# Merging narrow TensorE products into fewer bursts, and reordering the tail, in a fused attention and mixture kernel

## The edit

The attention's features of the queries reach TensorE in a transposed layout in one of two ways. Blocks below NF are transposed on TensorE and copied by ScalarE (`features_T`). The others are transposed in squares of 32 by VectorE and put in place by transfers (`feature_squares`, `features_of`). NF goes from 3 to 2. The query projections move from step 1 into the attention's step 4, and the key projections from step 9 to step 7 behind `normalised_T`. They write other banks, so their waits differ, and the order of VectorE's work follows. In the tail, dispatch starts ahead of the last block's logits, the hidden values are computed in parts of 512, 384 and 128 columns with VectorE taking the middle one, the combine products wait by groups of two blocks, and ScalarE issues the two stores of the remaining tokens.

```diff
-        NF = 3
+        NF = 2
...
         def kab_b(G):
-            return (bank[0:3] if G < NG else (bank_a, bank_b, bank_c))[G % NG]
+            return bank[G] if G < NG else psum[:, (7, 7, 6)[G % NG] * 512 + (0, AB * G3, 0)[G % NG]:][:, 0:AB * G3]
+        def ab_b(jn):
+            return bank_b if jn < NF else bank_c
...
+        H_PARTS = ((0, 512, bank[0]), (512, 896, bank[1]), (896, 1024, bank[2]))
...
-        o_b = [psum[:, n * 4 * 512:(n + 1) * 4 * 512].rearrange("p (t c) -> p t c", t=4)[:, :, 0:P] for n in range(2)]
+        def o_group(n):
+            return (n + 1) // 2
+        def o_b(n):
+            return psum[:, o_group(n) % 2 * 4 * 512:(o_group(n) % 2 + 1) * 4 * 512].rearrange("p (t c) -> p t c", t=4)\
+                [:, :, (n + 1) % 2 * P:((n + 1) % 2 + 1) * P]
...
@@ scalar, after the combine of the last columns
+            act.wait_ge(s_o_ready, OUT_ORDER.index(NB) + 1)
+            for x in range(2):
+                rows = out.rearrange("(n x s) d -> x s n d", x=2, s=S)[x, TM * P:S]
+                act.dma_start(rows, o_sb[x * SR:(x + 1) * SR, NB * HT:NT, :]).then_inc(s_out_stored, 16)
...
@@ vector, step
+                    if last_row(j, m):
+                        dve.wait_ge(s_hid_ready, i + 1)
+                        dve.wait_ge(s_out_done, i - NH + 1)
+                        dve.wait_ge(s_hh_ready, i)
+                        dve.tensor_copy(hh[m % NH][:, 0:w], hid[m % 2][:, 0:w]).then_inc(s_hh_ready, 1)
...
@@ vector, whole_block
-                    if c in (3, 6, 8) and keys_in(j):
-                        keys_T(NG * keys_in(j) + (3, 6, 8).index(c))
+                    key_c = (2, 5, 6) if first else (1, 2, 3)
+                    if c in key_c and keys_in(j):
+                        keys_T(NG * keys_in(j) + key_c.index(c))
...
-                    if c == 0 and j + 1 < NF:
-                        queries_T(j + 1)
-                    if c == (5 if j + 2 == NF else 0) and NF <= j + 2 <= NB:
+                    if c == (0 if keys_in(j) and not first else 3) and NF <= j + 2 <= NB:
                         queries_T(j + 2)
-                    step(j, c)
-                    if c == 1 and j + 1 < NF:
-                        features(j + 1)
-                    if c == (8 if j + 2 == NF else 1) and NF <= j + 2 <= NB:
-                        features(j + 2)
-                    if c == (9 if j + 2 == NF else 6 if j + 2 == NF + 1 else 2 if keys_in(j) else 3) and NF <= j + 2 <= NB:
-                        feature_squares(j + 2)
...
-                    if c == 4 and not last:
-                        attention(j + 1)
                     if c == 5 and not last:
                         mean_square(j + 1)
                     if c == 6 and not last:
                         normalised(j + 1)
+                    if c == 1 and j + 1 < NF:
+                        features(j + 1)
+                    step(j, c)
+                    if c == 5 and NF <= j + 2 <= NB:
+                        features(j + 2)
+                    if c == 8 and NF <= j + 2 <= NB:
+                        feature_squares(j + 2)
...
+                    if c == 4 and not last:
+                        attention(j + 1)
...
@@ tensor, whole_block
                             if j + 1 < NF:
                                 projections(j + 1)
-                            elif j + 2 <= NB:
-                                projections(j + 2)
-                        if c == 8 and j + 2 == NF:
-                            projections(j + 2)
-                        if c == 9 and keys_in(j):
-                            key_projections(keys_in(j), j)
                         if c == 4:
                             attention(j + 1, nb)
+                            if NF <= j + 2 <= NB:
+                                projections(j + 2)
...
                         if c == 7:
                             normalised_T(j + 1)
+                            if keys_in(j):
+                                key_projections(keys_in(j), j)
...
@@ tensor, tail
-            pe.wait_ge(s_yTlast_ready, 1)
-            mm(lT_b[0:NS, 0:WR], phi_sb[:, :], yT[:, 0:WR]).then_inc(s_lT_ps, 1)
             pe.wait_ge(s_y_ready, NB - NY)
-            finish(NB)
             pe.wait_ge(s_y_stored, YD * NY)
             pe.wait_ge(s_dispa_ready, 1)
             dispatch(0, NA // 2)
+            pe.wait_ge(s_yTlast_ready, 1)
+            mm(lT_b[0:NS, 0:WR], phi_sb[:, :], yT[:, 0:WR]).then_inc(s_lT_ps, 1)
+            finish(NB)
+            pe.wait_ge(s_dispa_ready, 2)
+            dispatch(NA // 2, NA - 4)
             pe.wait_ge(s_cmdiff_ready, 1)
             mm(bank_a[:, 2 * P:2 * P + 1], rep[0:NS, :], cm_diff[:, :]).then_inc(s_cmdiff_ps, 1)
-            pe.wait_ge(s_dispa_ready, 2)
-            dispatch(NA // 2, NA).then_inc(s_parta_ps, 1)
+            dispatch(NA - 4, NA).then_inc(s_parta_ps, 1)
...
             for n, j in enumerate(OUT_ORDER):
-                if later(n - 1):
-                    pe.wait_ge(s_o_ready, n - 1)
-                    pe.wait_ge(s_olast_ready, n - 1 - (n - 2 >= OUT_ORDER.index(NB)))
+                if o_group(n) >= 2 and o_group(n - 1) < o_group(n):
+                    gone = 2 * (o_group(n) - 2) + 1
+                    pe.wait_ge(s_o_ready, gone)
+                    pe.wait_ge(s_olast_ready, gone - (gone > OUT_ORDER.index(NB)))
```

More of the change, by code:

```diff
@@ L182, in fused_attention_moe @@
         part_b, lT_b, combT_b, slotT_b = bank[0], bank[1], bank[2:5], bank[7]
-        h_b, hT_b, so_b, sor_b = [bank[0], bank[1]], [bank[5], bank[6]], bank[0], bank[1]
+        hT_b, so_b, sor_b = [bank[5], bank[6]], bank[0], bank[1]
+        H_PARTS = ((0, 512, bank[0]), (512, 896, bank[1]), (896, 1024, bank[2]))
         h_slots = area3[:, 0, :]
@@ L302, in fused_attention_moe @@
         s_h_ready = sem("h_ready")
+        s_hq_ready = sem("hq_ready")
         s_hT_ps = sem("hT_ps")
@@ L329, in later_block, with last_row @@
             return j + 2 <= NB
+        def last_row(j, m):
+            return j == NB and m == C - 1
         def keys_in(j):
@@ L404, in _ @@
             load_queries(1)
+            features_of(NF)
             load_queries(2)
-            features_of(NF)
+            features_of(3)
             tokens_of(0)
@@ L419, in _ @@
             tokens_of(4)
+            features_of(NB)
             sp.wait_ge(s_wg_lo, NG)
@@ L424, in _ @@
                 sp.dma_start(w2_sb[:, e, :, :], w2[e].rearrange("(c p) d -> p c d", p=P)).then_inc(s_w2_loaded, 16)
-            features_of(NB)
             for j in range(5, NY):
@@ L430, in _ @@
             for n, j in enumerate(OUT_ORDER):
-                sp.wait_ge(s_o_ready, n + 1)
                 if j < NB:
+                    sp.wait_ge(s_o_ready, n + 1)
                     sp.wait_ge(s_olast_ready, n + 1 - (n > OUT_ORDER.index(NB)))
-                if j < NB:
                     b, t0 = j // 2, (j % 2) * HT
@@ L437, in _ @@
                     sp.dma_start(rows, o_sb[:, j * HT:(j + 1) * HT, :]).then_inc(s_out_stored, 16)
[L438 to L441, removed]
             sp.wait_ge(s_out_stored, 16 * (NB + 2))
@@ L580, in step @@
                 jm = j if m < C else j + 1
-                if m >= 0 and (m < C or j < NB):
+                if m >= 0 and (m < C or j < NB) and not last_row(j, m):
                     w, i = width(jm), C * j + m
@@ L677, in _ @@
             act.activation(comb_e, comb[:, 0:NT, :], ACT.Exp).then_inc(s_comb_ready, 1)
-            for hf in range(2):
-                act.wait_ge(s_h_ps, hf + 1)
-                act.activation(h_slots[:, hf * 512:hf * 512 + 512], h_b[hf][:, :], ACT.Relu).then_inc(s_h_ready, 1)
+            for n in (0, 2):
+                f0, f1, bk = H_PARTS[n]
+                act.wait_ge(s_h_ps, n + 1)
+                act.activation(h_slots[:, f0:f1], bk[:, 0:f1 - f0], ACT.Relu).then_inc(s_h_ready, 1)
             act.wait_ge(s_so_ps, 1)
@@ L690, in _ @@
                 if j < NB:
-                    act.wait_ge(s_o_ps, n + 1)
-                    act.activation(o_sb[:, HT * j + 3, :], o_b[n % 2][:, 3, :], ACT.Copy,
+                    act.wait_ge(s_o_ps, 2 * o_group(n) + 1)
+                    act.activation(o_sb[:, HT * j + 3, :], o_b(n)[:, 3, :], ACT.Copy,
                                    scale=crec[:, HT * j + 3:HT * j + 4]).then_inc(s_olast_ready, 1)
+            act.wait_ge(s_o_ready, OUT_ORDER.index(NB) + 1)
+            for x in range(2):
+                rows = out.rearrange("(n x s) d -> x s n d", x=2, s=S)[x, TM * P:S]
+                act.dma_start(rows, o_sb[x * SR:(x + 1) * SR, NB * HT:NT, :]).then_inc(s_out_stored, 16)
         @block.vector
@@ L754, in features @@
                     dve.wait_ge(s_qpT_ps, HP * jn)
-                a_ij, b_j = factors(bank_b[:, 0:nt * H * NP * R], nt * H)
+                a_ij, b_j = factors(ab_b(jn)[:, 0:nt * H * NP * R], nt * H)
                 dve.wait_ge(s_ab_ps, jn + 1)
@@ L884, in whole_block @@
```

(91 more changed lines are left out.)

## The program it belongs to

```python
# q, k, v: (4, 4, 1088, 32); S1, S2: (8, 32)
def phi(x):                                   # 64 features of each token and head
    a, b = x @ S1.T, x @ S2.T
    return outer(a, b).reshape(..., 64)
kv, z = sum_s phi(k)[s] (x) v[s], sum_s phi(k)[s]
x = (phi(q) @ kv) / (phi(q) @ z + 1e-6)       # -> tokens x 128

xn = x / sqrt(mean(x * x) + 1e-6) * rms_g     # gated layer, d_ff = 1536
y = (silu(xn @ w_gate) * (xn @ w_val)) @ w_out

l = y @ phi_w                                 # 4352 x 32 logits
d = exp(l - l.max(0)); d /= d.sum(0) + 1e-9   # dispatch, over tokens
slot_in = d.T @ y                             # 32 slots x 128
slot_out[e] = relu(slot_in[e] @ w1[e]) @ w2[e]   # w1[e]: 128 x 1024
c = exp(l - l.max(1)); c /= c.sum(1) + 1e-9   # combine, over slots
out = c @ slot_out
```

## Baseline

| | before |
|---|---|
| median of 3 runs | 302.82 us (302.8 to 304.63) |
| profiled execution, its own time | 303.96 us |
| span of the profile | 301.6 us |
| PE busy | 287.6 us (95%), 2545 products |
| VectorE (DVE) busy | 228.8 us (76%), 440 instructions |
| ScalarE (ACT) busy | 159.5 us (53%), 302 instructions |
| chain that ended last | PE 73%, DVE 12%, DMA 4%, issue 4%, ACT 3%, SPq 2% |

### Profiler output for the unedited kernel

One profiled execution on the slowest core, in us unless ns is written; L12 is line 12 of the kernel. 1 busy time (PEld: TensorE's weight loads), 2 busy tenths in 40 slices (PEclk: granted clock), 3 DMA queues, 4 the chain that ended last, 5 costly groups with the idle time before them and its releaser, 6 DMA issues.

```text
span 301.6 us, 6592 instructions
## 1 busy us (share of the span) xinstructions
PE 287.6 (95%) x2545; PEld 233.4 (77%) x2545; DVE 228.8 (76%) x440; ACT 159.5 (53%) x302; POOL 30.3 (10%) x50
## 2 busy tenths in 40 slices
PE   7789999999999989999999999999999999999983
PEld 6677787888787868888878788888788878797572
DVE  4747787976998797988788889797778668865423
ACT  1566654645566446346664473456446556547421
POOL 2087000000100010003100100020010003000000
PEclk9999999999999999999999999999999999999995
DMA  7999500000213123133112201982199311010016
GB/s 189 323 219 222 116 2 1 2 0 2 72 16 49 27 34 52 24 91 52 26 25 39 33 11 24 343 256 40 27 269 302 56 26 15 13 24 3 0 47 253
DMA packets 61040, 25.09 MB, mean 83 GB/s; under 512 B 45649, under 2 KB 57682, under 8 KB 61010
## 3 DMA queue, kind: packets, MB, share of 16 engines
q1 hardware_dynamic: 60722, 24.38, 33.5%
q10 hardware_dynamic: 288, 0.30, 0.3%
HBM read 17.45 MB, written 2.23 MB: 65 GB/s over the span
## 4 chain that ended last, share of the span: by engine, by line
PE 73%; DVE 12%; DMA 4%; issue 4%; ACT 3%; SPq 2%; DVEq 0%; ACTq 0%
PE bank L1006 70%; DMA area<-in_moe_w_out 4%; DVE hid L851 3%; DVE hl L857 3%; PE bank L1086 1%; ACT silu L578 1%; SPq L349 1%; DVE area L789 1%; DVE area L768 1%; DVE area L810 1%; DVE ssq L800 1%; DVE area L998 1%; PE bank L1047 1%; DVE area L744 0%; DVE area L759 0%
## 5 line engine op out<-in xcount | busy, mean ns | idle before, releaser
L851 DVE TENSOR_TENSOR hid<-bank,silu 128x512 f32<-128x512 f32 (+1 forms) x108 | 70.7, 655 | 42.7 <-ACT silu L578 20.8
L578 ACT ACTIVATE silu<-bank 128x512 f32<-128x512 f32 (+1 forms) x108 | 61.9, 573 | 70.9 <-PE bank L1006 70.2
L857 DVE TENSOR_TENSOR hl<-hid,hh 128x512 fp32r<-128x512 f32 (+1 forms) x108 | 71.2, 660 | 0.0
L586 ACT ACTIVATE hh<-hid 128x512 fp32r<-128x512 f32 (+1 forms) x108 | 64.9, 601 | 4.4 <-DVE hid L851 4.3
L1006 PE MATMUL bank<-xh,wgh 128*128 128x512 f32 (+1 forms) x108 | 42.4, 392 | 1.3 <-ACT xh L551 0.8
L1006 PE MATMUL bank<-hh,woh 128*128 128x512 f32 (+1 forms) x108 | 43.4, 402 | 0.0
L1006 PE MATMUL bank<-hh,wol 128*128 128x512 f32 (+1 forms) x108 | 41.1, 380 | 0.0
L1006 PE MATMUL bank<-xh,wvl 128*128 128x512 f32 (+1 forms) x108 | 41.1, 380 | 0.0
L1006 PE MATMUL bank<-xh,wgl 128*128 128x512 f32 (+1 forms) x108 | 41.0, 380 | 0.0
L1006 PE MATMUL bank<-xh,wvh 128*128 128x512 f32 (+1 forms) x108 | 41.0, 379 | 0.0
L1006 PE MATMUL bank<-hl,woh 128*128 128x512 f32 (+1 forms) x108 | 40.9, 379 | 0.0
(11 more groups left out here) (146 smaller groups left out, 336.2 us busy)
## 6 DMA issues: line engine op xcount, KB each, us to landing
area<-in_moe_w SPq DMA_DIRECT2D x1, 4096.0 KB, 14.5
area<-in_moe_w SPq DMA_DIRECT2D x8, 512.0 KB, 6.1
area<-area SPq DMA_DIRECT2D x96, 32.0 KB, 2.0
q_in<-in_q SPq DMA_DIRECT2D x16, 128.0 KB, 3.0
y_nat<-in_v SPq DMA_DIRECT2D x4, 512.0 KB, 6.3
out<-area SPq DMA_DIRECT2D x8, 256.0 KB, 2.5
area<-in_k SPq DMA_DIRECT2D x14, 128.0 KB, 5.7
y_nat<-area SPq DMA_DIRECT2D x112, 16.0 KB, 1.8
```

Source lines behind the costliest of these rows:

```text
L578: act.activation(silu[n][:, 0:w], gate_b[n][:, 0:w], ACT.Silu).then_inc(s_silu_ready, 1)
L586: act.activation(hh[m % NH][:, 0:w], hid[m % 2][:, 0:w], ACT.Copy).then_inc(s_hh_ready, 1)
L851: dve.tensor_tensor(hid[n][:, 0:w], val_b[n][:, 0:w], silu[n][:, 0:w], ALU.mult).then_inc(s_hid_ready, 1)
L857: dve.tensor_tensor(hl[m % NH][:, 0:w], hid[m % 2][:, 0:w], hh[m % NH][:, 0:w].bitcast(F32), ALU.subtract).then_inc(s_hl_ready, 1)
```

## Timing with the edit

Run time went up by 0.91%.

| | before | after |
|---|---|---|
| median | 302.81 us (302.46 to 304.63, 4 runs) | 306.13 us (305.69 to 307.56, 4 runs) |
| ratio, after to before | | 1.0091, 95% interval 1.0056 to 1.0127 |
| profiled execution, its own time | 303.96 us | 307.56 us |
| span of the profile | 301.6 us | 305.0 us |
| PE busy | 287.6 us | 285.6 us, 2553 products |

The change made the kernel 0.9% slower, although PE has 2.0 us less to do. These are three of the rows of 40 slices in the page of after (one slice is 7.62 us), and its chain that ended last. PEclk is the granted clock of TensorE: the share of its full clock, in tenths in this row, as a fraction in the text.

The account below looks back on a forecast made before the run. It took TensorE to bound the kernel in the blocks. Blocks 2.6 us and tail 2.6 us made 5.2 us, less 1 us for VectorE: 302.8 - 4.2 = 298.6 us, range 296.0 to 301.8.

Parts of the forecast that it names:

- VectorE gains two square transposes for block 2, off the path: Blocks: block 2's squares are extra VectorE work that doesn't lengthen the critical path; no time was charged for them there.
- opening premise: Blocks: TensorE is busy without a break, so product count and changes between wide and narrow products decide the time.
- The strongest way to the other side: VectorE, held up in order, delivers hidden values 0.8 us late in each of eight blocks: 305 us; slower by over 1%: 0.07.
- The deduction of 1 us for VectorE: 1 us taken off the gain: VectorE, busy 24 of 28 us per block, has its mean square waiting for ScalarE's squares.
- Terms in the blocks: Blocks: eight saved bursts, 1.6 us, and eight transposes saved in block 2, 1.0 us; together 2.6 us.
- saved bursts of narrow products: Two each in blocks 0, 2 and 4, one each in 6 and 1; eight at 0.2 us, 1.6 us.
- The row it was read from: Timeline before: wide products 0.32 us from a burst on either side, against 0.22 us undisturbed; read as 0.2 us per burst.
- The eight transposes of block 2: Block 2: eight narrow products on TensorE dropped, saving 1.0 us.
- Terms in the tail: Tail: dispatch 1.0 us, middle hidden values on VectorE 0.4 us, combine and stores 1.2 us; together 2.6 us.
- Dispatch ahead of the last logits: Tail: half of the dispatch, 1.09 us, moves into the wait for the last block's copy, saving 1.0 us.
- The three parts of the hidden values: Tail: VectorE taking the middle of the hidden values should give 0.4 us.
- The combine by groups: Tail: combine waits by groups, with two store issues on ScalarE, give 1.2 us; store bandwidth keeps the rest.

Follow-up runs that it names:

- the first spreading: Changed kernel with w2 loads spread: two experts each behind tokens of blocks 0, 1, 2, the first two behind the w1 load; 302.53 us beside 303.39.

## Afterwards

### Why the prediction was wrong

**The outcome and its main cause.** Forecast were 298.6 us (296.0 to 301.8) and faster; measured were 306.13 us beside 302.81. The main cause is one wait. VectorE writes the rearranged output of each block into a single buffer, yZ, and 16 transfers on SyncE's queue carry it away. In block 6 VectorE stood 7.46 us in front of that buffer, until the transfers of block 5's tokens had left it. TensorE stood 7.88 us behind it, and worked on at the lower of its two clock levels. The transfers were late because the feature squares of the queries (transposed by VectorE, then put in place on the same queue) had moved to step 8, and SyncE's queue held the squares of block 8 ahead of the 4 MB load of w2 (11.15 us to issue) and the tokens behind that. With everything of the change kept and only the load of w2 cut up and moved to stretches in which nothing urgent was in the queue or in the transfer engines, the kernel took 298.54 us beside 303.19, ratio 0.9832 (0.9779 to 0.9884). Against 1.0091 (1.0056 to 1.0127) the collision costs 2.6%, about 8 us, with an uncertainty of some 2 us.

**The step that failed** is "VectorE gains two square transposes for block 2, off the path". It counted the squares as work of VectorE alone. The sum has no term for when they are made or for what stands behind them in SyncE's queue, and its opening premise, that TensorE works through the blocks without a break, went with it. The squares of all the later blocks moved, by five or six steps: for block 8 the kernel before made them at 218.3 us, the changed kernel at 224.75 us, although TensorE was 6 us ahead. The tokens of block 5 then landed at 259.65 us in place of 253.73, and VectorE, now at the buffer at 252.28 us in place of 258.22, met them there. The whole diff has both halves: step 8 for all the squares, which the excerpt shows, and in SyncE's program, which it leaves out, the transfers of block 8's squares moved ahead of the load. The order of the queue alone is not the cause: moved in the kernel before it gave 304.14 us beside 303.53, and put back in the changed kernel it still gave 304.66 us beside 303.53, with a wait of 5.0 us for the squares. Nor is it the place in the queue alone: with the load issued from GpSimd's queue the kernel took 305.44 us beside 303.53, the squares landed in 6.5 us in place of 2.0, and TensorE waited 5.8 us for them. Not tested is the changed kernel with the squares put back to their early step and the load left in one piece.

**The strongest way to the other side** named nearly the right time (305 us) for the wrong reason, by luck: hidden values late by 0.8 us in each of eight blocks. VectorE did wait for ScalarE's squares, 4.7 us in seven times, but that didn't reach TensorE: with the load moved away, the longest wait of TensorE for VectorE was 0.7 us, at the start of the kernel. The deduction of 1 us for VectorE has nothing in the traces behind it.

**Terms in the blocks** (2.6 us forecast, 5.3 us measured). For the saved bursts of narrow products the sum had 1.6 us, eight at 0.2 us, and 1.6 us is what they gave, by luck: both factors were off. The row it was read from has the next wide product 0.07 us before the end of the burst (114.61 against 114.68), not 0.32 us behind it. And seven bursts were saved, not eight: block 0 keeps its own query projections. The query projections made in block 2 or 4 cost 0.83 us between wide products and 0.46 us at the side of the attention, so about 0.37 us are saved, four times (blocks 1, 2, 4 and 6). The key projections save almost nothing by their merge, three times: 1.41 us alone, about 1.36 us behind the transposes. But 2.0 us came from something not forecast: before, TensorE waited for VectorE's normalised x ahead of the transposes of step 7 in three blocks, 1.33 us of it in block 2 (timeline of PE, kernel before):

```profile
109.37 0.66 PE L1086 MATMUL bank<-ident,area 128*128 128x128 f32 x4 [1.33 <-DVE area L810]
```

With the key transposes earlier and the normalisation ahead of the step, none of these three waits is left. The eight transposes of block 2 were forecast at 1.0 us and gave 0.8 us. That is 4.4 us of the 5.3; the rest isn't assigned.

**Terms in the tail** (2.6 us forecast). In a pair of kernels that differ in the tail alone, with the load moved away in both, the traces give 1.6 us and the times 0.65 us (298.54 against 299.19), which their intervals don't tell from nothing or from 1.6. Dispatch ahead of the last logits gave 0.5 us (forecast 1.0). The last row on VectorE, not forecast, gave another 0.5. The three parts of the hidden values gave nothing (forecast 0.4): 5.03 us from the first product of the hidden values to the first of the slots' output, 4.93 us in the old tail. The combine by groups gave 1.46 us, of which the stores took back 0.8 (forecast 1.2 for both). In the measured kernel the tail gave nothing on the whole: its hidden values fell into 3.6 us of low clock and took 4.91 us, where the same products took 3.21 us with the load moved away.

**What stays open** is why the clock fell a second time in the tail, at 283 us. TensorE had been busy 4.95 of 5.00 us before it, with narrow products. It fell there too in the kernel with the load behind the tokens of block 5, 2.1 us of waiting ahead of it. It did not in the four other kernels with the same products in the same order: the one with no wait, and those with waits of 5.0 us (the old order of the queue), 5.8 us (the load on GpSimd's queue) and 3.7 us (the first spreading), all of which took 3.21 us for the hidden values. So a wait in the blocks doesn't bring it by itself.

### What to carry to other kernels

A stage that is moved later by a few steps must be followed through every queue that its result passes, up to what stands behind it there: here a 4 MB load that had room before, in a queue that ran 3.8 us later and then stood idle for 3.5 us, ended in 7.5 us of waiting in the next block. When the compute engines get faster, every transfer with a fixed place loses slack by the same amount: here 5.9 us, where the slack had been 4.5. Look up, for each single buffer, the time between the landing and the next writer in the profile before. Large loads that can be early should be cut up and put where the queue is idle, since here another queue didn't keep them out of the way of small transfers.

### What the runs showed of the hardware

- Issued from GpSimd's queue, 4 MB in packets of 3.7 KB made the small transfers of SyncE's queue land in 6.5 us in place of 2.0, and their issue slower (14.95 us for 16 in place of 10.40).
- The issue of a 512 KB load took SyncE 0.6 us where the transfer engines were free (1.22 us for two), 1.4 us on average where it followed its like (11.15 us for eight), and 4.4 us behind a 4 MB load (8.74 us for two).
- What a narrow burst costs at its beginning and end depends on its products: the same query projections cost 0.83 us alone and 0.46 us beside other narrow products, the key projections 1.41 us alone and 1.36 us behind transposes.
- After a pause of 7.88 us the granted clock stood at 0.53 over the next 3.8 us, which cost 1.4 us. In the tail it stood at 0.53 for another 3.6 us, and the hidden values took 4.91 us in place of 3.21; of the six kernels with this tail, two show that second fall.
